# Up products three steps ahead over four banks, last down products by accumulator, search visits at fixed places

**Trace summary.** The page is one execution under the profiler, slowest core; times in us unless marked ns, Lnnn a source line. Parts: engine busy times, 40 slices in busy tenths (PEclk is TensorE's granted clock), DMA queues, the critical chain, the costliest instruction groups (busy, mean ns, idle before and its releaser), DMA issues.

```text
span 884.7 us, 16491 instructions
## 1 busy us (share of the span) xinstructions
PE 787.2 (89%) x5794; PEld 729.7 (82%) x5794; DVE 610.4 (69%) x1776; ACT 288.5 (33%) x522; POOL 146.7 (17%) x186
## 2 busy tenths in 40 slices
PE   0899999533999999999999999999999999999995
PEld 0899999522779988987998799879987999999994
DVE  7768888888767866786677668766866782373321
ACT  4324444402333412342233224222422342252321
POOL 6546666201000200110011001100110020011001
PEclk9999999855999999999999999999999999999998
DMA  4867768206012300320041004002300230040000
GB/s 111 237 184 210 210 210 280 63 0 190 10 44 67 92 20 1 90 87 0 0 122 54 0 23 130 22 1 65 88 22 0 66 95 16 21 133 24 0 1 22
DMA packets 51624, 66.63 MB, mean 75 GB/s; under 512 B 6376, under 2 KB 42232, under 8 KB 51576
## 3 DMA queue, kind: packets, MB, share of 16 engines
q1 hardware_dynamic: 37352, 50.31, 18.8%
q10 hardware_dynamic: 11856, 7.87, 3.2%
q0 software_dynamic: 2368, 7.88, 3.0%
HBM read 57.88 MB, written 8.16 MB: 75 GB/s over the span
## 4 chain that ended last, share of the span: by engine, by line
PE 51%; DVE 22%; ACT 4%; issue 2%; POOL 1%; DMA 1%; DVEq 0%
PE psA L894 17%; PE acc L957 10%; PE psB L894 8%; PE acc L918 6%; PE psA L946 3%; PE psB L946 3%; DVE cmp L1171 2%; DVE ab_lo L1414 2%; ACT ab_hi L1135 2%; DVE w_lo L1333 2%; DVE ab L1410 2%; DVE w_lo L1329 1%; DVE at_slot L1309 1%; PE psT L969 1%; DVE w_hi L1331 1%
## 5 line engine op out<-in xcount | busy, mean ns | idle before, releaser
L894 PE MATMUL psA<-x_hi,wa 128*128 128x384 f32 x384 | 103.4, 350 | 1.6 <-DVE x_lo L1435 1.0
L858 POOL DMA_INDIRECT xg<-xs_dram,idx_g x24 | 25.0, 1043 | 478.2 <-DVE idx_g L1323 473.4
L1144 ACT COPY a_sb<-psA 128x384 f32<-128x384 f32 x96 | 46.1, 480 | 168.6 <-PE psB L946 168.6
L894 PE MATMUL psB<-x_hi,wb 128*128 128x384 f32 x384 | 100.1, 342 | 0.0
L957 PE MATMUL acc<-wo_hi,ab_hi 128*128 128x320 f32 x288 | 93.1, 323 | 1.0 <-DVE ab_lo L1414 1.0
L1410 DVE TENSOR_TENSOR ab<-a_sb,psB 128x384 f32<-128x384 f32 x96 | 53.1, 553 | 56.3 <-ACT a_sb L1144 56.0
L1414 DVE TENSOR_TENSOR ab_lo<-ab,ab_hi 128x384 fp32r<-128x384 f32 x96 | 53.6, 559 | 52.3 <-ACT ab_hi L1135 51.5
L957 PE MATMUL acc<-wo_lo,ab_hi 128*128 128x320 f32 x288 | 88.8, 308 | 0.0
L957 PE MATMUL acc<-wo_hi,ab_lo 128*128 128x320 f32 x288 | 88.8, 308 | 0.0
L1114 ACT ACTIVATE h_hi<-psA 128x384 fp32r<-128x384 f32 x64 | 31.4, 491 | 149.7 <-PE psA L894 149.7
L1135 ACT CAST ab_hi<-ab 128x384 fp32r<-128x384 f32 x96 | 49.2, 513 | 92.3 <-DVE ab L1410 89.0
(11 more groups left out here) (253 smaller groups left out, 1899.9 us busy)
## 6 DMA issues: line engine op xcount, KB each, us to landing
w_raw<-in_w_dram SPq DMA_DIRECT2D x32, 320.0 KB, 3.5
w_raw<-in_w_dram SPq DMA_DIRECT2D x32, 256.0 KB, 2.9
toks<-in_tok_dram SPq DMA_DIRECT2D x24, 324.0 KB, 3.7
qks<-in_qk_dram SPq DMA_DIRECT2D x48, 160.0 KB
w_raw<-in_w_dram SPq DMA_DIRECT2D x64, 64.0 KB, 2.9
gate<-in_tok_dram SPq DMA_DIRECT2D x6, 640.0 KB, 4.5
xs_dram<-y ACTq DMA_DIRECT2D x24, 160.0 KB, 3.6
qst<-in_qk_dram ACTq DMA_DIRECT2D x48, 60.0 KB
```

Source lines behind the costliest of these rows:

```text
L858: pool.indirect_dma_start(out=xg[:, t, 0:DM], out_offset=None, in_=xrows, in_offset=bass.IndirectOffsetOnAxis(ap=idx_g[:, t:t + 1], axis=0 ...
L894: last = pe.matmul(ps, w, x, start=(n == 0), stop=(mixed is not None and n == len(steps) - 1))
L1144: act.copy(a_sb[g % 2][:, :], psA[g % 2][:, 0:CAP]).then_inc(sm["a_copied"], 1)
```

**Timings so far.**

| | before |
|---|---|
| time, median of 3 | 884.4 us (882.84 to 887.16) |
| span of the profiled execution | 884.7 us |
| TensorE matmuls busy | 787.2 us, 89% of the span |
| VectorE busy | 610.4 us, 69% |
| ScalarE busy | 288.5 us, 33% |
| granted TensorE clock, mean | 0.964 |
| busy TensorE, 400 to 800 us | 385.96 of 400 us |

**Reference program.**

```python
# N = 3072 tokens, D = 320, E = 8 experts, F = 1024; second network: d_ff = 1536
def _moe_ref(x, w_gate, w1, w2):
    cap = N // E
    order = np.argsort(-(x @ w_gate).flatten())
    for idx in order:                       # best pairs (token, expert) first
        tok, e = int(idx) // E, int(idx) % E
        if assigned[tok] >= 0 or counts[e] >= cap:
            continue
        assigned[tok] = e
        counts[e] += 1
    for e in range(E):
        mask = assigned == e
        out[mask] = np.maximum(x[mask] @ w1[e], 0.0) @ w2[e]

def _moe2_ref(x, w_a, w_b, w_out):
    return (x @ w_a * (x @ w_b)) @ w_out
```

**Change tried.** The up products run up to three blocks ahead of the down products, over four banks (psA and psB in turn) and four h buffers. The last three h blocks are added accumulator by accumulator, the folded one (acc[2]) first, so that the operands of the second network come out one after another. The first pair consumes the high parts before the low parts and takes the folded third in the middle. The search visits stand at listed places inside the products, and VectorE's program is written out in the order that goes with them; transposes and weight splits stand earlier in the turn.

The diff, in which blocks of removed lines, and some lines of the first turn alone, are left out:

```diff
--- before.py
+++ after.py
@@ -675,9 +675,10 @@
 ABOVE = 70000.0
 SC = 4
 ST = TILES // SC
-SPLIT_EARLY = {0: 2, 2: 3}
+SPLIT_EARLY = {1: 2, 2: 3}
 WO_EARLY = 4
-SPLIT_AT = {6: 0, 7: 1, 9: 2, 10: 3}
+SPLIT_AT = {5: 0, 6: 1, 8: 2, 9: 3}
+AHEAD = 5
 NG = 3
 GJ = TILES // NG
 GI = GJ * 16
@@ -731,6 +732,7 @@
     h_lo = [sb(f"h_lo{n}", [P, CAP], F32R) for n in range(2)]
     ab_hi = [sb(f"ab_hi{n}", [P, CAP], F32R) for n in range(2)]
     ab_lo = [sb(f"ab_lo{n}", [P, CAP], F32R) for n in range(2)]
+    h_hi, h_lo = h_hi + ab_hi, h_lo + ab_lo
     o_sb = sb("o_sb", [P, T, DM])
     x2_turn, x2_sum = a_sb[1], ab[1]
@@ -790,6 +792,7 @@
     psB = [pb(f"psB{n}", [P, 512]) for n in range(2)]
     acc = [pb(f"acc{n}", [P, 512]) for n in range(3)]
     psT = pb("psT2", [P, 512])
+    up_in = [psA[0], psB[0], psA[1], psB[1]]
     at = 3 * P
@@ -882,80 +885,93 @@
                 last = pe.transpose(ps[:, j * P:(j + 1) * P], xg[:, t, j * P:(j + 1) * P], identf[:, :])
             last.then_inc(sm["t_done"], 1)
...
+        def products(steps, at):
+            for n, (ps, w, x, start, stop) in enumerate(steps):
+                if n in at:
+                    at[n]()
+                last = pe.matmul(ps, w, x, start=start, stop=stop)
             return last
-        def up(k, f, between=None):
+        def up(k, f, at={}):
             q, c = f // FQ, slice(f % FQ * P, (f % FQ + 1) * P)
             pe.wait_ge(sm["w_split"], k * Q + q + 1)
+            if f < 4:
+                at_least(pe, sm["ab_done"], 0 if isinstance(k, int) and k == 0 else (k - 1) * GT + GT - 1 + f // 2)
+            else:
+                pe.wait_ge(sm["h_ready"], k * FT + f - 3)
+            ps = up_in[f % 4][:, 0:CAP]
+            steps = [(ps, w[q][:, j, c], x[:, j, :], (j, i) == (0, 0), False)
+                     for j in range(2) for i, (w, x) in enumerate(((w1_hi, x1_hi), (w1_lo, x1_hi), (w1_hi, x1_lo)))]
+            steps += [(ps, w1_hi[q][:, 2, c], x[:, 2, :], False, x is x1_lo) for x in (x1_hi, x1_lo)]
+            products(steps, at).then_inc(sm["up_done"], 1)
+        def down_steps(k, f, m):
+            q, n, ends = f // FQ, f % 4, f == FT - 1
+            c = slice(m * P, (m + 1) * P)
+            if m < 2:
+                return [(acc[m][:, 0:CAP], w[q][:, f % FQ, c], x[n][:, :], f == 0 and j == 0, ends and j == 2)
+                        for j, (w, x) in enumerate(((w2_hi, h_hi), (w2_lo, h_hi), (w2_hi, h_lo)))]
+            high = (acc[2][:, 0:CAP], w2_hi[q][:, f % FQ, c], h_hi[n][:, :], f == 0, ends)
+            low = (acc[2][0:HALF, 0:CAP], w2_hi[q][:, f % FQ, 2 * P:DM], h_lo[n][:, :], False, False)
+            return [low, high] if ends else [high, low]
+        def down(k, f, at={}):
+            pe.wait_ge(sm["h_ready"], k * FT + f + 1)
             if f == 0:
...
+                at_least(pe, sm["o_copied"], T * k)
+            products([x for m in range(3) for x in down_steps(k, f, m)], at).then_inc(sm["down_done"], 1)
+        def down_ends(k, at={}):
+            for i, m in enumerate((2, 0, 1)):
+                for f in range(AHEAD, FT):
+                    if m == 2:
+                        pe.wait_ge(sm["h_ready"], k * FT + f + 1)
+                    before = (0, 6, 15)[i] + (f - AHEAD) * (2 if m == 2 else 3)
+                    last = products(down_steps(k, f, m), {n - before: x for n, x in at.items()})
+                last.then_inc(sm["x2_mm"], 1)
+        def pair_first(k, at={}):
+            if isinstance(k, int) and k == 0:
+                pe.wait_ge(sm["wab_lo"], 2 * Q + 4)
+            c = slice(0, P)
+            both = ((psA[0][:, 0:CAP], wa), (psB[0][:, 0:CAP], wb))
+            for i, j in enumerate((0, 2, 1)):
+                before = (0, 6, 10)[i]
+                here = {n - before: x for n, x in at.items()}
+                pe.wait_ge(sm["x2_hi_ready"], 3 * k + i + 1)
+                if j == 2:
+                    products([(ps, w[:, 2, c], x2_hi[:, 2, :], False, False) for ps, w in both], here)
                 else:
...
+                    products([(ps, w[:, j + 3 * lo, c], x2_hi[:, j, :], (j, lo) == (0, 0), False)
+                              for ps, w in both for lo in range(2)], here)
+                pe.wait_ge(sm["x2_ready"], 3 * k + i + 1)
+                behind = 2 if j == 2 else 4
+                last = products([(ps, w[:, j, c], x2_lo[:, j, :], False, j == 1) for ps, w in both],
+                                {n - behind: x for n, x in here.items()})
+            last.then_inc(sm["ab_mm"], 1)
+        def pair(k, g, at={}):
             at_least(pe, sm["ab_done"], k * GT + g - 1)
             c = slice(g * P, (g + 1) * P)
...
+            both = ((psA[g % 2][:, 0:CAP], wa), (psB[g % 2][:, 0:CAP], wb))
+            steps = [(ps, w[:, j + 3 * lo, c], x[:, j, :], (j, lo) == (0, 0) and x is x2_hi, False)
+                     for ps, w in both for j in range(2) for lo, x in ((0, x2_hi), (1, x2_hi), (0, x2_lo))]
+            steps += [(ps, w[:, 2, c], x[:, 2, :], False, x is x2_lo) for ps, w in both for x in (x2_hi, x2_lo)]
+            products(steps, at).then_inc(sm["ab_mm"], 1)
+        def project(k, g, at={}):
             pe.wait_ge(sm["ab_ready"], k * GT + g + 1)
             if isinstance(k, int) and k == 0 and g % GQ == 0:
                 pe.wait_ge(sm["wo_split"], g // GQ + 1)
             n = g % 2
             for t in range(T):
                 c = slice(t * P, (t + 1) * P)
-                for j, (w, x) in enumerate(((wo_hi, ab_hi), (wo_lo, ab_hi), (wo_hi, ab_lo))):
-                    last = pe.matmul(acc[t][:, 0:DM], x[n][:, c], w[:, g, :],
-                                     start=(g == 0 and j == 0), stop=(g == GT - 1 and j == 2))
+                last = products([(acc[t][:, 0:DM], x[n][:, c], w[:, g, :], g == 0 and j == 0, g == GT - 1 and j == 2)
+                                 for j, (w, x) in enumerate(((wo_hi, ab_hi), (wo_lo, ab_hi), (wo_hi, ab_lo)))],
+                                {i - 3 * t: x for i, x in at.items()})
                 if g == GT - 1:
                     last.then_inc(sm["out_mm"], 1)
             if g < GT - 1:
@@ -1017,46 +1033,51 @@
         pe.wait_ge(sm["x1_ready"], T)
         up(0, 0)
+        up(0, 1)
         def turn(k, beside):
             p = k + 1
+            def c(r):
+                return lambda: count(p, r)
+            def f(r):
+                return lambda: gather_counts(p, r)
+            def s(r):
+                return lambda: spread(p, r)
             search = beside == "search"
...
+            up_at, down_at, pair_at, project_at, ends_at = {}, {}, {}, {}, {}
+            if search:
+                up_at = {2: {4: c(0)}, 3: {2: f(0), 6: s(0)}, 4: {4: f(1)}, 5: {5: f(2)}, 6: {0: c(3), 6: f(3)}, 7: {6: c(4)}}
+                down_at = {0: {6: c(1)}, 1: {0: s(1), 7: c(2)}, 2: {1: s(2)}, 3: {2: s(3)}, 4: {4: f(4)}}
+                ends_at = {0: s(4), 8: c(5), 14: f(5), 18: s(5)}
+                pair_at = {0: {4: c(6), 12: f(6)}, 1: {0: s(6), 12: c(7)}, 2: {9: c(8), 15: f(8)},
+                           3: {3: c(9), 9: f(9), 13: s(9)}, 4: {2: f(10), 7: s(10)}}
+                project_at = {0: {3: f(7), 7: s(7)}, 1: {3: s(8)}, 2: {5: c(10)}, 3: {4: lambda: total(p)}}
+            if beside:
+                pair_at |= {5: {10: lambda: ranks(p)}, 7: {4: lambda: slots(p, 2), 13: lambda: slots(p, 3)}}
+                project_at |= {5: {0: lambda: slots(p, 0), 4: lambda: slots(p, 1)}}
+            up(k, 2, up_at.get(2, {}))
+            up(k, 3, up_at.get(3, {}))
+            for i in range(AHEAD):
+                down(k, i, down_at.get(i, {}))
+                if i + 4 < FT:
+                    up(k, i + 4, up_at.get(i + 4, {}))
+            down_ends(k, ends_at)
+            pair_first(k, pair_at.get(0, {}))
             for g in range(GT):
-                r = FT + g
                 if g < GT - 1:
...
+                    pair(k, g + 1, pair_at.get(g + 1, {}))
+                elif beside:
                     pe.wait_ge(sm["x1_ready"], T * (k + 2))
                     up(k + 1, 0)
...
+                    up(k + 1, 1)
+                project(k, g, project_at.get(g, {}))
+                if beside and 7 <= g < 7 + T:
+                    turn_tile(k + 1, g - 7)
         turns(pe, turn)
     @block.scalar
@@ -1107,25 +1128,28 @@
             early = isinstance(k, int) and k == 0
             for f in range(FT):
                 act.wait_ge(sm["up_done"], k * FT + f + 1)
-
-                at_least(act, sm["down_done"], k * (FT - 1) + f - 1)
                 if f == 0:
                     at_least(act, sm["x2_mm"], 3 * k)
-                act.activation(h_hi[f % 2][:, :], psA[f % 2][:, 0:CAP], ACT.Relu).then_inc(sm["h_hi_ready"], 1)
-                if f == 0 and not early:
+                if f == 2:
+                    at_least(act, sm["out_mm"], T * k)
+                if f >= 4:
+                    act.wait_ge(sm["down_done"], k * AHEAD + f - 3)
```

(232 more changed lines are left out.)

44 lines of the change are left out of this document (removed).

**Effect.** New time over old: 0.9892, so faster.

The changed kernel takes 877.8 us (median of four runs) against 885.8 us for the kernel before, measured beside it. One of the four was disturbed and took 1553.6 us, and comparisons go by the others, which took 874.1, 874.9 and 880.7 us. Their ratio to the kernel before is 0.9892, 95% interval 0.9862 to 0.9922: 1.1% faster, some 9.6 us.

The account below looks back on a forecast made before the run. TensorE was taken to set the pace, with only its waits for VectorE, 21 us, to win. Gains of 17 us less 5 us given back left 12 us off 884.4: 872 us, 862 to 885 us in 8 of 10 cases.

Parts of the forecast that it names:

- 17 us of waits closed: TensorE's waits in the expert turns: 4 + 6.5 + 2 + 3.6 + 1 us to be gained, before the give-back.
- 5 us given back: Subtracted for fixed places too early in some rounds and for last low parts of weights ahead of a product's last low part.
- the whole stake: TensorE's gaps from 236 us on, 21 us in all, were all there was to win, since no product is added or removed.
- Operand waits: TensorE's 1.0 us of waits for the second network's first operands; the change was to give 1 us.
- Waits of the search: TensorE's waits for compares before counts (8.7 us) and full flags before spreads (7.0 us), most of which were to shrink or go.
- most of 7.0 us before spreads (6.5 us): Four h buffers and visits 17 products apart were to remove the waits for full flags before spreads, 6.5 us.
- 5.6 us of 8.7 us before counts: Waits for compares: about 2 us from the later count wait of a turn and 3.6 us from the first count.
- The wait before the first count of a turn: Largest gap, 1.14 us; to shrink by 0.6 us per turn, 3.6 us in six, but stay.
- The reason given for it to stay: Keys for the first count are still made after the last low part of weights, with two operations of 0.69 us.
- Waits for the next expert's tokens: TensorE waited 4.3 us for transposed tokens; transposing one block earlier was to take nearly all of it, 4 us.
- The way to slower: VectorE some 0.4 us late to half of 33 visits in six turns adds 40 us, giving 907 us; slower had chance 0.13.

**Why the prediction was right, and where its sum was not.**

The forecast was faster, 872 us in a range of 862 to 885 us. Measured were 877.8 us and 1.1% less than before. The direction and the range held, but most terms of the sum were off, partly against each other, so that the nearness of the number is in part luck. The sum had 17 us of waits closed less 5 us given back, and took the waits for the whole stake. In the loop of experts 20.6 us of marked waits were closed and 14.7 us of new ones opened. The loop gained 8.0 us, 2.1 us more than the waits in it fell.

**Main cause.** Most of the gain rests on the order of TensorE's own products around the middle of a turn: the last three h blocks added accumulator by accumulator, the folded one first, the first pair taking the high parts before the low ones, and the deeper lead that this end needs. The last turn shows it best, since neither a search nor gathered tokens stand in it. It took 75.44 us before and 74.03 us after, a gain of 1.41 us. With the old end and old first pair put back in the changed kernel it took 75.07 us, and with the up products one block less ahead 74.72 us; the two together lose more than the gain, so they overlap. Turns 1 to 5, which hold a search, gained 1.66 us each in the mean. The better places of the visits brought little more by themselves, since new waits ate most of what they closed, but they let this gain show in the search turns too. In the whole kernel, the old end and first pair put back alone gave 888.5 us, a ratio of 1.0033 to the kernel before, and the loop grew from 648.0 to 657.6 us (656.1 us before the change). Of the 10.4 us that turns 1 to 7 had gained, 7.7 us went with it. These prices can't be added up, because the parts need each other: VectorE's order at the end of a turn, put back alone, cost the loop 19 us.

With the old end put back TensorE waits twice in each turn for the low parts of the second network's operands (0.30 and 0.47 us, 5.8 us in sixteen waits). A wait costs more than its mark. In the last turn of the kernel before, two products and the first of the pair behind them:

```profile
822.68 0.34 PE L921 MATMUL acc<-h_lo,w_hi 128*64 128x384 f32 x1
822.85 0.34 PE L924 MATMUL acc<-h_hi,w_hi 128*128 128x384 f32 x1
823.57 0.58 PE L894 MATMUL psA<-x_hi,wa 128*128 128x384 f32 x2 [0.38 <-DVE x_lo L1435]
824.00 0.34 PE L894 MATMUL psA<-x_lo,wa 128*128 128x384 f32 x1
```

In the stream a product starts 0.17 us after the one before it; here it is 0.72 us, so 0.55 us are lost where 0.38 us are marked, and the restart loses another 0.08 us (0.43 us for two products). In the changed kernel the same product starts 0.18 us after the one before it.

**Operand waits: the mis-sized term.** The prediction gave this part 1 us, because the list of waits before showed only that. In the kernel before, search visits waited in the same stretch and covered it. In turn 2 there were three such waits, the first of 0.28 us and these two:

```profile
416.70 0.26 PE L969 MATMUL psT<-ohc,cmp 128*128 128x64 bf16 x3 [0.31 <-DVE cmp L1171]
420.93 0.18 PE L988 MATMUL psT<-full,ones 128*128 128x15 bf16 x1 [0.90 <-DVE full L1221]
```

In the changed kernel those visits don't wait, and with the old end put back the operand waits stand in every turn. A term must be sized in the kernel as it will be, not in the list of waits before.

**Waits of the search: right in kind.** The forecast was that most of 7.0 us before spreads (6.5 us) and 5.6 us of 8.7 us before counts would go. Spread waits fell by 4.9 us to 2.1 us, less than forecast, and those before counts went out of the list, more than forecast; 4.0 us of waits before gathered counts are new. The wait before the first count of a turn was to shrink by 0.6 us in six turns. It stood in five (1.14 to 1.19 us in turns 1 to 5) and is gone in all of them. The reason given for it to stay was wrong. The last split of the weights is as long as before (0.69 us for each large part) but now fills the time in which VectorE used to wait for ScalarE, 0.58 us a block. With VectorE's order in blocks 7 to 11 put back alone, the first count waited 0.85 to 0.88 us again, and the kernel took 897.3 us. With only the splits moved earlier in the kernel before, the waits before counts fell to 3.9 us, but the kernel took 921.2 us, since the splits then stood ahead of the one-hot rows (20.8 us of waits). So the order pays as a whole, and this move of it alone doesn't.

**Waits for the next expert's tokens: one closed, one opened.** Nearly all of 4.3 us was to go, since the transposes come a block earlier. The wait before the first up product did go, but 4.5 us of a new one stand before the third transpose. The old wait was for the last token part, which VectorE made behind 2.1 us of weight splits. The new one is for VectorE to empty the bank of the transposes, and that operation stands behind 1.8 us of the proposal. With it moved ahead of the rest of the proposal the kernel took 870.4 us, and the loop 5.6 us less than with the change. This gain was left lying.

**What was given back: too small at 5 us.** New waits come to 14.7 us: before the third transpose 4.5 us, before projections 3.9 us more than before, for one-hot rows 2.3 us, for gathered counts 4.0 us. Some of this varies from execution to execution: with the same program in turns 1 to 7, the waits for one-hot rows were 1.2 us in the kernel in which a split of the first turn was moved. All marked waits of the loop fell from 23.7 to 17.8 us, by 5.9 us, where the sum had 17 less 5. Turns 1 to 7 gained 10.4 us, and the first turn gave 2.4 us of it back: it takes 88.2 us against 85.8 us before. Its marked waits grew by 1.2 us, a gap of 2.67 us before a gathered count foremost, which stands behind extra weight splits of that turn. The granted clock falls to 0.50 behind this gap, for about 3.4 us. Full-speed time lost in the first 14 us of the loop is 2.3 us before and 3.3 us with the change, so the clock is some 1.0 us of the loss. Moving a split behind the first flags changed nothing in that turn (88.20 us): the gap came back as 0.84 and 1.62 us. Whether another order of VectorE helps there stays open.

**The lead.** With the up products one block less ahead the kernel took 882.6 us, 0.8% more by the ratios, and the first halves of the eight turns took 6.0 us more. The only new wait, up to 0.5 us in each turn, stands before the last h block's low part. The third block of lead is not there to hide the making of h in the run, but to let the last blocks be taken by accumulator. The Trainium skill, "Perfetto Trace Analysis", section "Optimizing Tensor Performance", says that independent groups of matmuls should rotate through different PSUM banks, so that emptying one overlaps the next. The trace agrees in that with four banks in place of two, the deeper lead and the new end, the first half of a turn without a search fell from 24.43 to 23.50 us. With one block less of lead it took 24.20 us and with the old end 23.95 us, both over four banks; the number of banks alone was not tried.

**The way to slower** was that fixed places make VectorE late to many visits. It happened to few: six spreads of up to 0.6 us and four gathered counts, 6.1 us in all.

**What to carry to other kernels.**

Where one engine waits in many places, rank the waits by what stands next in line, since closing one uncovers another in the same stretch: here a part that showed 1 us in the waits was worth 9.5 us of loop time in the changed kernel. When a transfer or a transpose is moved earlier, move what frees its buffer with it; otherwise a new wait can take the place of the one that was closed, with nearly the same total. Count the waits as well as their sum, since each costs more than its mark. Fill the turnaround between two engines with work that is due anyway, and keep consumers that need a whole accumulator last in an order in which they end one after another.

**What the runs showed of the hardware.**

A short gap on TensorE can cost about twice its length, when the clock falls behind it. With VectorE's order put back, a gap of 1.92 us was followed by some 3.4 us at a granted clock of 0.50, the 1.2 GHz level, in all six search turns. Three transposes took up to 0.88 us there, not 0.52. Each of these falls lost 1.7 us of full-speed time, 10.3 of the 12.0 us that this kernel lost, and the marked waits of its loop had grown by 10.2 us. The changed kernel has gaps of 1.05 and 0.76 us in the same place, and its granted clock stayed at 1.00. The length of a gap doesn't decide it alone. With the splits moved earlier in the kernel before, a gap of 2.18 us stood in each of seven turns, and the clock fell in five of them. In the first turn a gap of 2.66 to 2.68 us stands at the same place in five kernels: with the end of the first half put back it was followed by no fall, though a gap of 1.28 us came behind it, and in the four others the clock fell. The Trainium skill, "TensorE: Matmul & The Clock Gate", section "Part 1: The HAM clock gate", says that activity releases the throttle; the traces agree in that the clock was back at 1.00 after 3 to 6 us of products without a marked gap.
